# Routing of a mixture-of-experts layer: the first expert's list and rows ahead of the second phase's search, the first weight matrix in two loads

**Profiler page.** One profiled execution on the slowest core, in us unless ns is written; L12 is line 12 of the kernel. 1 busy time (PEld: TensorE's weight loads), 2 busy tenths in 40 slices (PEclk: granted clock), 3 DMA queues, 4 the chain that ended last, 5 costly groups with the idle time before them and its releaser, 6 DMA issues. The chain is left out here.

```text
span 756.6 us, 16703 instructions
## 1 busy us (share of the span) xinstructions
PE 691.5 (91%) x5161; PEld 647.0 (86%) x5161; DVE 494.3 (65%) x1485; ACT 293.1 (39%) x764; POOL 405.4 (54%) x550
## 2 busy tenths in 40 slices
PE   0899999999547999999999999789999999999996
PEld 0799999999426898998999999549999999999996
DVE  5799999999566676867775543736463655546651
ACT  4322223222004554555535546206252544526430
POOL 8787878887107836575766766513241135142351
PEclk9999999999656999999999999789999999999998
DMA  8977667762564333444344543726534066071510
GB/s 275 236 187 198 187 182 186 194 180 66 161 184 143 114 95 118 131 151 134 95 128 120 168 135 110 232 67 231 173 96 146 14 213 215 20 224 50 179 38 21
DMA packets 99643, 109.60 MB, mean 145 GB/s; under 512 B 39053, under 2 KB 83726, under 8 KB 99568
## 3 DMA queue, kind: packets, MB, share of 16 engines
q1 hardware_dynamic: 88384, 84.27, 38.8%
q0 software_dynamic: 4080, 12.61, 5.1%
q10 hardware_dynamic: 7104, 11.80, 4.7%
HBM read 89.45 MB, written 20.02 MB: 145 GB/s over the span
## 5 line engine op out<-in xcount | busy, mean ns | idle before, releaser
L560 POOL TENSOR_TENSOR parts_w2l<-all_w,parts_w2h 128x320 fp32r<-128x320 f32 x128 | 111.5, 894 | 136.9 <-ACT parts_w2h L547 136.5
L620 DVE SCALAR_TENSOR_TENSOR l_hl<-bank,l_hh 128x384 fp32r<-128x384 f32 (+1 forms) x168 | 82.8, 494 | 108.5 <-ACT l_hh L616 107.8
L616 ACT ACTIVATE l_hh<-bank 128x384 fp32r<-128x384 f32 (+1 forms) x168 | 73.7, 439 | 166.3 <-PE bank L601 166.3
L597 PE MATMUL bank<-l_xh,parts_w1h 128*128 128x384 f32 x256 | 91.6, 358 | 3.4 <-DVE l_xh L590 1.6
L598 PE MATMUL bank<-l_xl,parts_w1h 128*128 128x384 f32 x256 | 87.1, 340 | 0.0
L599 PE MATMUL bank<-l_xh,parts_w1l 128*128 128x384 f32 x256 | 86.8, 339 | 0.0
L607 PE MATMUL bank<-parts_w2h,l_hh 128*128 128x320 f32 x232 | 74.6, 321 | 0.0
L608 PE MATMUL bank<-parts_w2l,l_hh 128*128 128x320 f32 x232 | 71.7, 309 | 0.0
L609 PE MATMUL bank<-parts_w2h,l_hl 128*128 128x320 f32 x232 | 71.6, 309 | 0.0
L1490 PE MATMUL bank<-parts_w2h,l_hh 128*128 128x320 f32 x192 | 65.8, 343 | 0.0
L554 POOL TENSOR_TENSOR parts_w1l<-all_w,parts_w1h 128x384 fp32r<-128x384 f32 x64 | 62.1, 1005 | 0.2
(11 more groups left out here) (255 smaller groups left out, 1811.3 us busy)
## 6 DMA issues: line engine op xcount, KB each, us to landing
all_w<-in_moe_w SPq DMA_DIRECT2D x16, 1024.0 KB, 5.4
all_w<-in_moe_w SPq DMA_DIRECT2D x10, 1280.0 KB, 6.4
all_w<-in_moe_w SPq DMA_DIRECT2D x32, 256.0 KB, 6.5
all_w<-in_moe_w ACTq DMA_DIRECT2D x6, 1280.0 KB, 7.7
att_kT<-in_kT SPq DMA_DIRECT2D x24, 256.0 KB, 2.8
att_qD<-in_qT SPq DMA_DIRECT2D x48, 128.0 KB, 3.1
att_qT<-in_qT SPq DMA_DIRECT2D x24, 256.0 KB, 3.1
rows<-tok_pad SPq DMA_DIRECT2D x8, 483.0 KB, 7.3
```

Source lines behind the costliest of these rows:

```text
L560: ops.tensor_tensor(sh.w2l[:, r, p, :], sh.w2[:, p, :], sh.w2h[:, r, p, :].bitcast(FP), ALU.subtract).then_inc(sh.w2_low, 1)
L597: T.matmul(dst, sh.w1h[:, r, k, f], xh[:, k, :], start=k == 0, stop=False)
L616: return nc.scalar.activation(hh, src, ACT.Relu)
L620: return nc.vector.scalar_tensor_tensor(hl, src, 0.0, hh.bitcast(FP), ALU.max, ALU.subtract)
```

**Starting point.**

| what | before |
|---|---|
| median of 3 runs (lowest, highest) | 758.09 us (756.23, 765.08) |
| profiled execution, its own time | 758.32 us |
| profiled execution, span | 756.6 us |
| PE busy | 691.5 us (91%) |
| VectorE (DVE) busy | 494.3 us (65%) |
| ScalarE (ACT) busy | 293.1 us (39%) |
| GpSimd (POOL) busy | 405.4 us (54%) |

**Computes.**

```python
def _moe_ref(x, w_gate, w1, w2):
    N, D = x.shape                      # 3072, 320
    E = w_gate.shape[1]                 # 8
    cap = N // E                        # 384
    logits = x @ w_gate
    for idx in np.argsort(-logits.flatten()):
        tok, e = (int(idx) // E, int(idx) % E)
        if assigned[tok] >= 0 or counts[e] >= cap:
            continue
        assigned[tok] = e
        counts[e] += 1
    ...
    for e in range(E):
        mask = assigned == e
        h = np.maximum(x[mask] @ w1[e], 0.0)     # w1[e] 320 x 1024
        out[mask] = h @ w2[e]                    # w2[e] 1024 x 320
```

**Change tried.** The list of the first expert goes ahead of the second phase's pivots on VectorE and TensorE, and on ScalarE ahead of the copy of the pivots; these pivots go to another bank. The row tiles go between the second phase's steps. The second phase's last codes, bounds, search and close move into slot 0, behind up product 0 on TensorE and behind the low part of hidden tile 0 on VectorE. The first expert's first matrix is loaded in two halves of columns, with a semaphore for each. Constants are set later, and four small operations of `close` are done ahead of the flag's load into a register (`marks`), in every phase.

```diff
@@ -526,6 +526,16 @@
     eng.dma_start(sh.w2[:, :, :], w2.rearrange("(f p) n -> p f n", p=P)).then_inc(sh.w2_in, 16)
 
 
+def load_w1_halves(eng, sh, w1):
+
+    full = 2 * P
+    for h in range(2):
+        cols, landed = slice(h * F // 2, (h + 1) * F // 2), (sh.w1_first, sh.w1_in)[h]
+        eng.dma_start(sh.w1[:, 0:2, cols], w1[0:full, cols].rearrange("(j p) n -> p j n", p=P)).then_inc(landed, 16)
+        for half in (slice(0, P // 2), slice(P // 2, P)):
+            eng.dma_start(sh.w1[half, 2, cols], w1[full:DM, cols]).then_inc(landed, 16)
+
+
 W1LOAD, W2LOAD = 16 * 3, 16
 
 
@@ -534,7 +544,9 @@
 
 def split_high_w1(nc, act, sh, s, r, p):
 
-    if p == 0:
+    if s == 0 and p == 0:
+        act.wait_ge(sh.w1_first, W1LOAD)
+    elif p == (0 if s else FT // 2):
         act.wait_ge(sh.w1_in, s * W1LOAD + W1LOAD)
     f = slice(p * P, (p + 1) * P)
     nc.scalar.activation(sh.w1h[:, r, :, f], sh.w1[:, :, f], ACT.Copy).then_inc(sh.w1_high, 1)
@@ -643,8 +655,8 @@
         M, eq = sh.L, sb("eq", [P, NT, NE])
         best, v, eid = (sb(n, [P, NT]) for n in ("best", "v", "eid"))
         choice = sb("choice", [P, NE, NT], BF)
-        pivot, lower, upper, star, code, missed = (
-            sb(n, [P, 1]) for n in ("pivot", "lower", "upper", "star", "code", "missed"))
+        pivot, lower, upper, next_upper, star, code, missed = (
+            sb(n, [P, 1]) for n in ("pivot", "lower", "upper", "next_upper", "star", "code", "missed"))
         prow, scr, scr_bar = (sb(n, [P, P]) for n in ("prow", "scr", "scr_bar"))
         above, above8 = sb("above", [P, NT, P], BF), sb("above8", [P, NT, C8], BF)
         reach, reach8 = sb("reach", [NE, 2, P], BF), sb("reach8", [NE, 2, C8], BF)
@@ -721,6 +733,10 @@
 
             return k + t + (k > 0)
 
+        def pivot_bank(k, t):
+
+            return p_s if (k, t) == (1, 0) else p_a
+
         def work(n):
 
             return p_W[n % 3]
@@ -741,7 +757,11 @@
                 e = sp.value_load(order_i[0:1, k:k + 1], min_val=0, max_val=NE - 1)
                 if k:
                     sp.wait_ge(sh.w1_low, FT * k)
-                load_w1(sp, sh, a["moe_w1"][bass.ds(e, 1), :, :].rearrange("e k n -> (e k) n"))
+                w1 = a["moe_w1"][bass.ds(e, 1), :, :].rearrange("e k n -> (e k) n")
+                if k:
+                    load_w1(sp, sh, w1)
+                else:
+                    load_w1_halves(sp, sh, w1)
                 if k:
                     sp.wait_ge(sh.w2_low, FT * k)
                 load_w2(sp, sh, a["moe_w2"][bass.ds(e, 1), :, :].rearrange("e k n -> (e k) n"))
@@ -804,7 +824,7 @@
             def pivot_row(k, t=0):
 
                 act.wait_ge(piv_psum, test(k, t) + 1)
-                nc.scalar.activation(prow[:, :], p_a[:, 0:P], ACT.Copy).then_inc(prow_done, 1)
+                nc.scalar.activation(prow[:, :], pivot_bank(k, t)[:, 0:P], ACT.Copy).then_inc(prow_done, 1)
 
             def sides(k):
 
@@ -845,11 +865,14 @@
 
             pivot_row(0, 0)
             pivot_row(0, 1)
+            sides(0)
             pivot_row(1)
-            sides(0)
-            high_w1(0, range(FT))
-            for j in range(CT):
-                row_tile(0, j)
+            high_w1(0, range(0, FT // 2))
+            row_tile(0, 0)
+            high_w1(0, range(FT // 2, 6))
+            row_tile(0, 1)
+            high_w1(0, range(6, FT))
+            row_tile(0, 2)
             for e in range(NE):
                 kn = opens(e)
                 for f in range(FT):
@@ -892,21 +915,12 @@
             V, d = nc.vector, dve.drain
             go = dve.alloc_register("rt_go")
 
-            V.memset(un, 0.0)
-            V.memset(star_sum, 0.0)
-            V.memset(upper[:, :], BIG)
-            V.memset(ones_row[:, :], 1.0)
-            V.memset(half_t[:, :], 0.5)
-            V.memset(ones_p, 1.0)
-            V.memset(tiny[:, :], 1e-9)
-            V.tensor_copy(pivot[:, :], M[:, 0, 0:1])
-            for g in range(2):
-                V.tensor_scalar(prefix[:, g, NT:], slot_col[:, 0:1].to_broadcast([P, 2]), 0.5, None, ALU.mult)
             V.tensor_reduce(best[:, :], M[:, :, :], AX.X, ALU.max)
             d()
             V.tensor_copy(pivot[:, :], best[:, 0:1])
             V.drain().then_inc(pivots_ready, 1)
             V.tensor_copy(v[:, :], best[:, :])
+            V.memset(upper[:, :], BIG)
 
             def choices():
 
@@ -981,10 +995,18 @@
                     V.tensor_copy(x[32 * b:32 * (b + 1)], x[0:32])
                 d()
 
+            def marks():
+
+                V.tensor_scalar(same, eid[:, :], star[:, :], None, ALU.is_equal)
+                V.tensor_scalar(closing, order[:, :], star[:, :], NEG, ALU.is_equal, ALU.mult)
+                V.tensor_scalar(next_upper[:, :], lower[:, :], 1.0 + 2.0 ** -22, 1e-30, ALU.mult, ALU.add)
+                V.tensor_scalar(upper_b, lower[:, :], 1.0 - 2.0 ** -22, 1e-30, ALU.mult, ALU.add)
+
             def search(k):
 
                 prod = above[:, :, :].rearrange("p i q -> p (i q)")[:, 0:NE * C8 * NT].rearrange("p (e c i) -> p e c i", e=NE, c=C8)
                 a8 = above8[:, :, :].rearrange("p i c -> p (i c)").rearrange("p (c i) -> p c i", c=C8)
+                marks()
                 dve.reg_load(go, missed[0:1, 0:1].bitcast(I32))
                 with dve.While(lambda: dve.snap(go) > 0):
                     if k == 0:
@@ -1078,35 +1100,32 @@
                     V.scalar_tensor_tensor(tie[:, :], tie_rank[:, :], lim[:, :], tie[:, :], ALU.is_gt, ALU.mult)
                     d()
                     V.scalar_tensor_tensor(v[:, :], tie[:, :], -BIG, v[:, :], ALU.mult, ALU.add)
+                    marks()
                     d()
                     dve.reg_load(go, missed[0:1, 0:1].bitcast(I32))
 
             def close(k):
-                V.tensor_scalar(same, eid[:, :], star[:, :], None, ALU.is_equal)
-                V.tensor_scalar(closing, order[:, :], star[:, :], NEG, ALU.is_equal, ALU.mult)
+                d()
+                V.scalar_tensor_tensor(listed[:, :], v[:, :], lower[:, :], same, ALU.is_ge, ALU.mult)
                 V.tensor_scalar(order_i[0:1, k:k + 1], star[0:1, :], -1.0, float(NE), ALU.mult, ALU.add).then_inc(order_ready, 1)
                 V.tensor_tensor(star_sum, star_sum, star[:, :], ALU.add)
-                V.tensor_scalar(upper[:, :], lower[:, :], 1.0 + 2.0 ** -22, 1e-30, ALU.mult, ALU.add)
-                V.tensor_scalar(upper_b, lower[:, :], 1.0 - 2.0 ** -22, 1e-30, ALU.mult, ALU.add)
-                d()
-                V.scalar_tensor_tensor(listed[:, :], v[:, :], lower[:, :], same, ALU.is_ge, ALU.mult)
+                V.tensor_tensor(upper[:, :], next_upper[:, :], upper_b, ALU.max)
+                d()
+                V.tensor_tensor_scan(run[:, k % 2, :], ones_p, listed[:, :], 0.0, ALU.mult, ALU.add)
                 if k < NE - 2:
                     V.tensor_tensor(M[:, :, :], M[:, :, :], per_tile(closing), ALU.add)
-                    V.tensor_tensor(upper[:, :], upper[:, :], upper_b, ALU.max)
-                d()
+                d()
+                V.tensor_copy(n_run[:, k % 2:k % 2 + 1], run[:, k % 2, NT - 1:NT]).then_inc(run_ready, 1)
 
             def close_list(k):
 
-                g = k % 2
                 V.scalar_tensor_tensor(un, listed[:, :], NEG, un, ALU.mult, ALU.add)
                 if k < NE - 2:
                     V.tensor_reduce(best[:, :], M[:, :, :], AX.X, ALU.max)
-                V.tensor_tensor_scan(run[:, g, :], ones_p, listed[:, :], 0.0, ALU.mult, ALU.add)
-                d()
-                if k < NE - 2:
+                    d()
                     V.tensor_tensor(v[:, :], best[:, :], un, ALU.add)
-                V.tensor_copy(n_run[:, g:g + 1], run[:, g, NT - 1:NT]).then_inc(run_ready, 1)
-                if k < NE - 2:
+                    if k == 0:
+                        list_bases(0)
                     d()
                     below(upper[:, :])
                     V.drain().then_inc(pivots_ready, 1)
@@ -1203,8 +1223,16 @@
             choices()
             for i in range(AC):
                 compare(0, i, 0)
+            V.memset(un, 0.0)
+            V.memset(star_sum, 0.0)
+            V.memset(ones_p, 1.0)
             reached(0, 0)
             first_bound(0)
+            V.memset(ones_row[:, :], 1.0)
+            V.memset(half_t[:, :], 0.5)
+            V.memset(tiny[:, :], 1e-9)
+            for g in range(2):
+                V.tensor_scalar(prefix[:, g, NT:], slot_col[:, 0:1].to_broadcast([P, 2]), 0.5, None, ALU.mult)
             for i in range(AC):
                 compare(0, i, 1)
             reached(0, 1)
@@ -1214,34 +1242,35 @@
             close_list(0)
 
             choices()
-            list_bases(0)
-            compare(1, 0)
-            compare(1, 1)
             list_rows(0)
-            for i in range(2, AC):
+            for i in range(AC):
                 compare(1, i)
             reached(1)
+            row_tile(0, 0)
             first_bound(1)
```

(33 more changed lines are left out.)

**After the run.** Run time went up by 0.61%.

| what | before | changed |
|---|---|---|
| median of 20 runs (lowest, highest) | 757.8 us (755.78, 766.03) | 766.18 us (757.41, 769.29) |
| ratio, with its 95% interval | | 1.0061 (1.0031 to 1.0091) |
| profiled execution, time and span | 758.32 and 756.6 us | 768.79 and 767.1 us |
| PE busy, DVE busy (share of the span) | 691.5 (91%), 494.3 (65%) | 701.9 (91%), 492.7 (64%) |

What follows compares the result with a forecast made beforehand. TensorE, busy 91% of the span, was taken to set the end, gaining only where it idles. 3.3 us gained ahead of slot 0 less 2.7 given back left 0.6, forecast as 757.0 us, range 753.5 to 760.5.

Steps and rivals of the forecast that it cites:

- 2.7 us given back in it: Slot 0: TensorE waits about 1.9 us for the third phase's pivots and 0.8 us more for the second expert's list.
- The rival of the prediction: Slot 0: waits of about 2 us each hold the clock at 1.2 GHz, some 4 us more, ending at 761 us.
- the first up product starts 3.3 us earlier: Routing ahead of slot 0: count ends 1.5 us earlier, count to first product takes 6.4 us instead of 8.2.
- 3.3 us of bounds, flag and close move behind the hidden tile, pivots ready 9.1 us after the first product: Slot 0, VectorE: third phase's pivots ready at 9.1 us instead of 5.5, so TensorE waits about 1.9 us.
- the second expert's list costs 0.8 us more on top: Slot 0: the list follows from the same VectorE queue, adding about 0.8 us to TensorE's earlier 1.15 us wait.
- the halved load sets nothing: First expert's first matrix: its halved load need only arrive before ScalarE needs it; no time counted.

**Why the prediction was wrong.**

The prediction said 757.0 us, 753.5 to 760.5, with a gain of 3.3 us ahead of slot 0 and 2.7 us given back in it. The median is 766.18 against 757.8 us, ratio 1.0061 (1.0031 to 1.0091). The direction was wrong and the range did not hold the median. What failed is the sum itself: it put the waits in slot 0 (slot 0 is the work of the first expert, eight up products and the down products) at their own length and nothing behind them, and it took 3.3 us ahead of slot 0 that did not come.

**The main cause.** In slot 0 one VectorE comparison of the third routing phase takes about 4.7 us instead of 0.68, because it falls into five operations that GpSimd runs end to end (the splits, which make the low parts of the weight matrices). TensorE idles 2.7 us for it and goes on at 1.2 GHz; the comparison and what follows it cost 4.6 us. Holding GpSimd's run until the comparisons were done took the median from 764.7 to 758.5 us (seven runs, none above 761.5; both kernels with matmuls on constants at the start, which keep the late rise of the clock in the attention stage out of it). The prediction named no such meeting, on neither side, though the trace of before has it in the next slot: two comparisons take 3.38 us there instead of 1.28, at a cost of 0.19 us to TensorE. In slot 0 at full clock comparisons and splits miss each other by 0.24 to 0.25 us, before the change and after it. The changed kernel's own profiled execution is one that missed. The collision in slot 0 itself was seen in profiled runs with a mean clock of 0.953; that nine of the changed kernel's own 20 runs (764.0 to 766.9 us) have it too is inferred from the same clock and time. Of the other five at 764.6 us and more the one that was profiled had lost 8.3 us ahead of the routing, in the attention stage; four are open.

**What sets it off.** The rival of the prediction, that the waits of about 2 us in slot 0 hold the clock at 1.2 GHz for some 4 us more, was right in its mechanism. The clock had risen and fell again, and by the third phase's count TensorE had lost 2.1 us to it, less than the 4; the price was too small because it stopped there. The low clock also makes the last hidden tiles late, and with them the comparisons behind them in VectorE's order. With TensorE's two waits filled by 12 idle matmuls and nothing else changed, the median was 758.1 us against 764.7 and no run above 759. The range ended below this rival's 761 us; it is the usual case: seven of 10 runs of the changed kernel with matmuls at its start show the clock of 0.953 that goes with it.

**Step: the first up product starts 3.3 us earlier.** It failed. Counted from the end of the first logits it came 0.3 us earlier (38.5 against 38.8). The list itself was early: the gather was issued 24.7 us after the logits instead of 27.8, and the second phase's count ended 1.9 us earlier, where 1.5 was said. What failed is the stretch from that count to the first product, put at 6.4 us in place of 8.2: it took 9.8. The gathered rows took 7.3 us to land instead of 3.4, and TensorE, which the prediction had waiting for the count only, stood 3.8 us for them. The prediction took for granted that a gather issued earlier lands earlier; here it was issued into the middle of 2.8 MB of weight loads (1.5 MB for the first matrix, 1.3 MB for the second). With the second matrix held back until the rows were there, the landing fell from 7.0 to 5.2 us and the product came 1.4 us earlier: part of it is shown, the rest is open.

**Step: 3.3 us of bounds, flag and close move behind the hidden tile, pivots ready 9.1 us after the first product.** Right in size. The block took 3.4 us and the pivots' product began 9.2 us after the first up product. TensorE's wait for it was 1.8 us, predicted 1.9. (The terms given, 5.5 and 3.3 us, add up to 8.8 and not to the 9.1 that was written; likewise 758.1, the median then known, less 0.6 is 757.5, and 757.0 goes a little further, for better overlap than counted.)

**Step: the second expert's list costs 0.8 us more on top.** Not as said: the two waits share the delay. In the changed kernel's profile the list cost no wait at all behind the 1.8 us for the pivots. With matmuls at the start the waits were 0.61 and 1.95 us, in the variant with the second matrix loaded late 1.45 and 1.31, in that with GpSimd's run held 1.29 and 1.34; together 2.6 to 2.8 us where the prediction had 3.9. Before it was 1.15 in all. The wait of 1.95 us is the one behind which the clock fell. Counted from the first up product to the list's matmul, slot 0 gave back 2.5 us in the changed kernel's profile (14.2 against 11.7), near the 2.7 of the sum, but part of it is products at 1.2 GHz.

**Step: the halved load sets nothing.** In the changed kernel's profile TensorE never waited for ScalarE's share of the splits. Whether the halves share in the slow gather was not tried.

**What of the change is left without the collision.** Little: 758.5 us with the run held and 758.1 with the waits filled, against 756.6 for the kernel before with the same early matmuls (757.1 to 757.6 without), though the first two were run beside the 757.1 and the last beside the 757.6. The time won by the earlier list is spent in the gather, which the sum did not have, and in slot 0, which it did; the kernel came out 1 to 2 us slower instead of 0.6 faster. Putting the second phase's close back ahead of slot 0 gave 759.2 us, with the low clock of 0.953 still in four of 10 runs.

**What to carry to other kernels.**

When a change moves VectorE work by a few microseconds, look in the timeline at what GpSimd does at the new place, not only at TensorE: a run of its instructions end to end can cost a VectorE operation many times its length, and a margin of 0.24 us is none. Price a TensorE wait of 1.5 to 2 us with the clock behind it, and then follow the slower products to the next engine that waits on them. An indirect gather issued earlier, into a bulk load, need not land earlier; order the load behind it or count its landing from the end of the traffic. And where the times fall into groups, get a profile of the commonest group before settling on a cause.

**What the runs showed of the hardware.**

- A VectorE tensor_tensor with two SBUF inputs that met five back-to-back GpSimd operations was held through the four boundaries between them: it took about 4.7 us instead of 0.68 and ended 0.5 us behind the end of the run (seen in two profiles). Against two such operations two comparisons took 3.4 us instead of 1.28, in four slots of every profile.
- In slot 0 the granted clock fell to 0.50 within 2 us behind a wait of 1.95 us, behind one of 1.77 us, and in another profile behind one of 1.40 us; in others it stayed at 1.00 through waits of 1.15, 1.31, 1.34 and 1.45 us. The length of the wait alone did not settle it.
- In the attention stage of the changed kernel's profiled execution the matmuls took 661 ns instead of 395 (128x256) from 30 to 45 us, though TensorE was always busy by the records and the windows list a clock of 1.00 there; they reached full rate behind 45.5 us, in the kernel before at about 29. With matmuls on constants at the start none of six profiled executions showed it.
- Row gathers of 128 rows landed in 3.4 to 4.1 us (median) beside the end of the weight loads and in 7.0 to 7.8 us in their middle; with the second matrix held back it was 5.2 us.
